# Routing of the first batch in single steps, gate weights and ranks at other places, and 24 identity turns

**Trace summary.** The page is one execution under the profiler, slowest core; times in us unless marked ns, Lnnn a source line. Parts: engine busy times, 40 slices in busy tenths (PEclk is TensorE's granted clock), DMA queues, the critical chain, the costliest instruction groups (busy, mean ns, idle before and its releaser), DMA issues.

```text
span 960.8 us, 16616 instructions
## 1 busy us (share of the span) xinstructions
PE 918.4 (96%) x5115; PEld 759.3 (79%) x5116; DVE 448.7 (47%) x866; ACT 364.0 (38%) x795; POOL 506.0 (53%) x633
## 2 busy tenths in 40 slices
PE   5999999999999799999999999998799999999997
PEld 4888888877776588788888888887688878887886
DVE  5787888878886654522222222222443333433222
ACT  3677777787666222122222222221222222222221
POOL 5656777777771459959859191968871000000000
PEclk9899999999999899999999999999899999999999
DMA  9432332532200547685844243436322010001001
GB/s 207 125 80 43 71 64 76 150 86 43 50 21 37 172 153 242 210 310 202 269 167 165 97 149 114 136 135 222 123 72 59 23 45 23 23 1 44 1 1 44
DMA packets 102292, 102.19 MB, mean 106 GB/s; under 512 B 69712, under 2 KB 69712, under 8 KB 101712
## 3 DMA queue, kind: packets, MB, share of 16 engines
q1 hardware_dynamic: 90400, 73.27, 25.5%
q0 software_dynamic: 4480, 14.68, 5.0%
q10 hardware_dynamic: 7344, 13.37, 3.9%
HBM read 78.50 MB, written 22.81 MB: 105 GB/s over the span
## 4 chain that ended last, share of the span: by engine, by line
PE 85%; DVE 5%; POOL 4%; issue 3%; ACT 2%; DMA 1%; ACTq 0%; DVEq 0%; POOLq 0%; SPq 0%
PE o_ps L1379 7%; PE sc_ps L1331 6%; PE pt_ps L1368 6%; PE d_ps L1630 5%; PE d_ps L1632 5%; PE d_ps L1631 5%; PE y_ps L1493 4%; PE y_ps L1494 4%; PE y_ps L1495 4%; PE g_ps L1607 4%; PE g_ps L1609 4%; PE h_ps L1454 4%; PE g_ps L1608 4%; PE h_ps L1456 4%; PE h_ps L1455 4%
## 5 line engine op out<-in xcount | busy, mean ns | idle before, releaser
L589 POOL TENSOR_TENSOR w<-w_raw,w 128x1024 fp32r<-128x1024 f32 x72 | 172.5, 2396 | 6.0
L1107 DVE TENSOR_TENSOR ht_lo<-ht_ps,ht_hi 128x512 fp32r<-128x512 f32 x56 | 36.2, 686 | 213.0 <-ACT ht_hi L828 213.0
L503 POOL TENSOR_SCALAR w<-w_raw 128x1024 fp32r<-128x1024 f32 (+1 forms) x88 | 87.2, 990 | 76.2 <-PE y_ps L1495 61.0
L745 ACT ACTIVATE probs<-sc_ps,stats 128x768 f32<-128x768 f32 x96 | 95.3, 993 | 20.5 <-DVE stats L929 19.9
L927 DVE TENSOR_REDUCE one_max<-sc_ps 128x1 f32<-128x768 f32 x96 | 92.0, 958 | 7.0 <-PE sc_ps L1331 4.2
L1368 PE MATMUL pt_ps<-ident,probs 128*128 128x128 f32 x576 | 89.6, 277 | 5.1 <-DVE turned_p L955 4.0
L1454 PE MATMUL h_ps<-w,xt_hi 128*128 (+1 forms) x224 | 91.5, 408 | 2.7 <-issue 2.1
L1493 PE MATMUL y_ps<-w,ht_hi 128*128 (+1 forms) x224 | 87.4, 390 | 2.5 <-DVE ht_lo L1107 2.5
L1331 PE MATMUL sc_ps<-k,q 128*128 128x384 f32 x384 | 86.1, 346 | 3.2 <-ACT probs L745 3.2
L833 ACT ACTIVATE y_sb<-y_ps 128x512 f32<-128x512 f32 x28 | 16.7, 598 | 190.5 <-PE y_ps L1495 190.5
L1456 PE MATMUL h_ps<-w,xt_lo 128*128 (+1 forms) x224 | 88.9, 397 | 0.0
(11 more groups left out here) (240 smaller groups left out, 1833.5 us busy)
## 6 DMA issues: line engine op xcount, KB each, us to landing
w_raw<-in_moe_w SPq DMA_DIRECT2D x32, 1024.0 KB, 5.2
y_slots<-y_sb ACTq DMA_DIRECT2D x28, 256.0 KB, 2.0
x_slots<-x_sb SPq DMA_DIRECT2D x27, 256.0 KB, 3.1
k_in<-in_k SPq DMA_DIRECT2D x32, 192.0 KB, 3.1
q_in<-in_q SPq DMA_DIRECT2D x32, 192.0 KB, 3.9
xg<-x_slots ACTq DMA_DIRECT2D x23, 256.0 KB, 3.1
w_raw<-in_moe_w_in SPq DMA_DIRECT2D x4, 1024.0 KB, 4.7
w_raw<-in_moe_w_out SPq DMA_DIRECT2D x4, 1024.0 KB, 5.2
```

The costliest lines, as they stand in the source:

```text
L589: G.tensor_tensor(lo, src, hi.bitcast(F32), ALU.subtract).then_inc(w_sem, 1)
```

**Timings so far.**

| | before |
|---|---|
| time, median of 3 | 960.52 us |
| the profiled execution's own time | 962.49 us |
| its span | 960.8 us |
| TensorE busy | 918.4 us (96%) |
| VectorE busy | 448.7 us (47%) |
| ScalarE busy | 364.0 us (38%) |
| GpSimd busy | 506.0 us (53%) |
| chain that ended last | TensorE 85%, VectorE 5%, GpSimd 4%, issue 3%, ScalarE 2%, DMA 1% |
| mean granted TensorE clock | 0.987 |

**Task.**

```python
# attention: 2 batches, 8 heads, 768 positions, head size 64
mask = q_bucket[:, :, :, None] == k_bucket[:, :, None, :]      # signs of q @ proj and k @ proj, 6 bits
scores = np.where(mask, scale * q @ k.T, -1e9)
attn = exp(scores - max) / (sum + 1e-09)
x = (attn @ v) laid out as 1536 tokens x 512

# mixture of 8 experts, the best 2 for each token (D 512, F 1024)
noisy = x @ w_gate + log1p(exp(x @ w_noise)) * noise
top2 = the two best of 8;  top2_w = softmax of their logits
out[token] += top2_w * (relu(x[token] @ w1[e]) @ w2[e])        # for each chosen e

# dense block (D 512, F 2048)
h = x @ w_in;  g = h - tanh(h);  return g @ w_out
```

**Patch.** In the loop, batch 0's routing is laid out over single steps, numbered `n` from the start of iteration `LIST_FROM`: two tiles' best eight in a step, one tile's indices in a step, one tile's lane marks of the first list in a step. The first places are summed in step 20 (was 14), the first list in step 29 (was 19), and its gather is issued in step 30 (was 20), without the wait for it in GpSimd's loop. The lane numbers of batch 0 are worked out behind the loop, and marked ahead of batch 1's routing. The gate weights are made ahead of the list of the tiles from `EARLY` on, and GpSimd's wait before it gathers tiles 5 and 6 counts that list as the third of `routed`. On TensorE the second half of tile 0's first product stands ahead of the last ranks, 24 identity turns into an unused bank stand ahead of the first tiles' list, and the turns of tiles 1 and 2 stand inside and behind tile 0's second product. The tile `lane0_h` lies at another place in memory, and a semaphore is new.

```diff
                         pool.wait_ge(zero_fill, 16 * (SLOT_TILES - 2 * N // P))
-                    if isinstance(it, int) and (it, r) == (LIST_FROM + 1, 8):
+                    if isinstance(it, int) and (it, r) == (LIST_FROM + 2, 6):
                         pool.wait_ge(rows_first, 16)
...
                         gather_x(first_rows(0), 0, x_rows[0:S]).then_inc(xg_first[0], 16)
-                    if isinstance(it, int) and (it, r) == (LIST_FROM + 1, 10):
-                        pool.wait_ge(xg_first[0], 16)
             over_heads(pool, body)
...
                     split_piece(1, c, half)
-            pool.wait_ge(routed, 4)
+            pool.wait_ge(routed, 3)
             G.iota(tail_lanes[:], pattern=[[1, 2 * P]], base=0, channel_multiplier=0, allow_small_or_imprecise_dtypes=True).then_inc(tail_consts, 1)
...
-            def noisy_logits(b):
+            def noise_part(b):
                 ts = slice(b * NT, (b + 1) * NT)
...
                 link(V.tensor_tensor(noisy[:, ts], soft[:, ts], noise_sb[:, ts], ALU.mult))
+            def logit_part(b):
+                ts = slice(b * NT, (b + 1) * NT)
                 link(V.tensor_tensor(noisy[:, ts], lg[:, ts, 0:E], noisy[:, ts], ALU.add))
-            def best(b):
-                for t in range(b * NT, (b + 1) * NT):
+            def best(first, end):
+                for t in range(first, end):
                     ins = V.max(top8[:, t, :], noisy[:, t, :])
-                    (link if t % NT == NT - 1 else inner)(ins)
+                    (link if t == end - 1 else inner)(ins)
...
-            def choices(b):
+            def index_values(b):
                 ts = slice(b * NT, (b + 1) * NT)
                 link(V.tensor_copy(idxf[:, ts], idx8[:, ts, 0:2]))
-                if b == 1:
-                    V.tensor_tensor(gap[:], top8[:, :, 1], top8[:, :, 0], ALU.subtract).then_inc(gap_sem, 1)
-                for c in range(2):
-                    link(V.tensor_tensor(pick[:, c, ts], iota_e[:].rearrange("p (o e) -> p o e", o=1).to_broadcast([P, NT, E]),
-                                         idxf[:, ts, c:c + 1].to_broadcast([P, NT, E]), ALU.is_equal))
+            def pick_choice(b, c):
+                ts = slice(b * NT, (b + 1) * NT)
+                link(V.tensor_tensor(pick[:, c, ts], iota_e[:].rearrange("p (o e) -> p o e", o=1).to_broadcast([P, NT, E]),
+                                     idxf[:, ts, c:c + 1].to_broadcast([P, NT, E]), ALU.is_equal))
+            def add_choices(b):
+                ts = slice(b * NT, (b + 1) * NT)
                 V.tensor_tensor(both[:].rearrange("p (t e) -> p t e", e=E)[:, ts], pick[:, 0, ts], pick[:, 1, ts], ALU.add).then_inc(both_sem, 1)
...
-            def first_list(it, r):
-                at = (it - LIST_FROM, r)
-                if at == (0, 4):
+            def first_list(n):
+                if n == 4:
                     dve.wait_ge(route_in, 80)
...
                     dve.wait_ge(token_consts, 1)
-                    noisy_logits(0)
-                elif at == (0, 6):
-                    best(0)
-                elif at == (0, 8):
-                    best_index(0, NT // 2)
-                elif at == (0, 10):
-                    best_index(NT // 2, NT)
-                elif at == (1, 0):
-                    choices(0)
-                elif at == (1, 4):
+                    noise_part(0)
+                elif n == 5:
+                    logit_part(0)
+                elif n in (6, 7, 8):
+                    best(2 * (n - 6), 2 * (n - 6) + 2)
+                elif 9 <= n < 9 + NT:
+                    best_index(n - 9, n - 8)
+                elif n == 15:
+                    index_values(0)
+                elif n in (16, 17):
+                    pick_choice(0, n - 16)
+                elif n == 18:
+                    add_choices(0)
+                elif n == 21:
                     link(V.scalar_tensor_tensor(key0[:], both[:, 0:NT * E].rearrange("p (t e) -> p t e", e=E)[:, :, 0], -8.0 * P,
                                                 place0[:, 0:NT * E].rearrange("p (t e) -> p t e", e=E)[:, :, 0], ALU.mult, ALU.add))
-                    first_lanes(0)
-                elif at == (1, 5):
-                    first_lanes(1)
-                elif at == (1, 10):
-                    link(V.tensor_tensor(picked0[:], pick[:, :, 0:NT, :].rearrange("p c t e -> p c (t e)"),
-                                         place0[:, 0:NT * E].rearrange("p (o n) -> p o n", o=1).to_broadcast([P, 2, NT * E]), ALU.mult))
-                    link(V.tensor_reduce(slot0_f[:], picked0[:].rearrange("p c (t e) -> p (c t) e", e=E), AX.X, ALU.add))
-                elif at == (2, 0):
-                    link(V.tensor_copy(slot0_u[:], slot0_f[:]))
-                    link(V.tensor_scalar(lane0_u[:], slot0_u[:], P - 1, None, ALU.bitwise_and))
-                    link(V.tensor_copy(lane0_h[:].rearrange("p c t -> p (c t)"), lane0_u[:]))
-                elif it == LIST_FROM + 2 and r in (2, 4, 6, 8):
-                    n = (r - 2) // 2
-                    mark_lanes(n // 2, n % 2 * (NT // 2), NT // 2, lane0_h[:, n // 2, n % 2 * (NT // 2):(n % 2 + 1) * (NT // 2)])
-                elif at == (2, 10):
-                    link(V.tensor_scalar(short0[:], place0[:, NT * E:NT * E + 1], 9.0 * P, -1.0, ALU.min, ALU.mult))
-                    V.tensor_scalar(gap_rows[0:1, NT:TT + 1, 0:1].rearrange("p t e -> p (t e)"), short0[0:1, 0:1].to_broadcast([1, NT + 1]),
-                                    9.0 * P, None, ALU.add).then_inc(gap_set, 1)
-            def first_lanes(half):
-                ts = slice(half * (NT // 2), (half + 1) * (NT // 2))
-                V.tensor_tensor(lane_hot[:, TT + NT:][:, ts], lanes[:].rearrange("p (o k) -> p o k", o=1).to_broadcast([P, NT // 2, P]),
-                                key0[:, ts].rearrange("p (j o) -> p j o", o=1).to_broadcast([P, NT // 2, P]), ALU.is_equal).then_inc(first_hot, 1)
-            def first_sums(it, r):
-                at = (it - LIST_FROM, r)
-                if at == (1, 2):
-                    dve.wait_ge(scored, 12 * it + r + 3)
+                elif 22 <= n < 22 + NT:
+                    t = n - 22
+                    V.tensor_tensor(lane_hot[:, TT + NT + t, :], lanes[:], key0[:, t:t + 1].to_broadcast([P, P]), ALU.is_equal).then_inc(first_hot, 1)
+            def first_sums(n, r):
+                if n == 20:
+                    dve.wait_ge(scored, 12 * LIST_FROM + n + 3)
                     link(V.tensor_scalar(place0[:], sc_ps[:, r % 2, 0, HALF:HALF + BLOCKS], 8.0 * P, None, ALU.add))
-                elif at == (1, 7):
-                    dve.wait_ge(scored, 12 * it + r + 3)
+                elif n == 29:
+                    dve.wait_ge(scored, 12 * LIST_FROM + n + 3)
                     V.tensor_copy(slot_token[:, 0:1], sc_ps[:, r % 2, 0, HALF:HALF + 1]).then_inc(first_listed, 1)
+            def lanes_of_first_batch():
+                link(V.tensor_scalar(short0[:], place0[:, NT * E:NT * E + 1], 9.0 * P, -1.0, ALU.min, ALU.mult))
+                V.tensor_scalar(gap_rows[0:1, NT:TT + 1, 0:1].rearrange("p t e -> p (t e)"), short0[0:1, 0:1].to_broadcast([1, NT + 1]),
+                                9.0 * P, None, ALU.add).then_inc(gap_set, 1)
+                link(V.tensor_tensor(picked0[:], pick[:, :, 0:NT, :].rearrange("p c t e -> p c (t e)"),
+                                     place0[:, 0:NT * E].rearrange("p (o n) -> p o n", o=1).to_broadcast([P, 2, NT * E]), ALU.mult))
+                link(V.tensor_reduce(slot0_f[:], picked0[:].rearrange("p c (t e) -> p (c t) e", e=E), AX.X, ALU.add))
+                link(V.tensor_copy(slot0_u[:], slot0_f[:]))
+                link(V.tensor_scalar(lane0_u[:], slot0_u[:], P - 1, None, ALU.bitwise_and))
+                link(V.tensor_copy(lane0_h[:].rearrange("p c t -> p (c t)"), lane0_u[:]))
...
                     if isinstance(it, int):
-                        first_sums(it, r)
+                        first_sums(g - 12 * LIST_FROM, r)
                     if not (last and r >= 10):
...
                     if isinstance(it, int):
-                        first_list(it, r)
+                        first_list(g - 12 * LIST_FROM)
             over_heads(dve, body)
+            lanes_of_first_batch()
             row_sums(PAIRS - 1, 10)
...
-            noisy_logits(1)
-            best(1)
+            for c in range(2):
+                mark_lanes(c, 0, NT, lane0_h[:, c, :])
+            noise_part(1)
+            logit_part(1)
+            best(NT, TT)
             best_index(NT, TT)
-            choices(1)
+            index_values(1)
+            V.tensor_tensor(gap[:], top8[:, :, 1], top8[:, :, 0], ALU.subtract).then_inc(gap_sem, 1)
+            for c in range(2):
+                pick_choice(1, c)
+            add_choices(1)
...
             V.tensor_copy(tile_expert[:], expert_f[:]).then_inc(routed, 1)
-            mark_tiles(EARLY, SLOT_TILES)
-            dve.wait_ge(token_sem, 2)
```

(35 more changed lines are left out.)

**Estimate beforehand.** The prediction took TensorE to bound the kernel. From 960.5 us it took 2.2 us for the attention loop and 0.3 us for GpSimd's earlier start, giving 958.0 us, with a range of 955.5 to 960.8 us.

**Effect.** Change in run time: -0.41%.

The changed kernel took 958.2 us, the median of 20 runs (955.21 to 960.19), against 961.54 us for the kernel before in 20 runs beside it. The ratio is 0.9959 (95% interval 0.995 to 0.9969), so a gain of 0.41%, some 3.3 to 3.9 us. The profiled execution took 957.97 us with a span of 956.2 us; before, the span was 960.8 us.

The account below looks back on a forecast made before the run.

Parts of the forecast that it names:

- predicted to give 2.2 us: Attention loop: routing spread thinner, lane numbers and marks taken out, gives back 2 to 2.5 us, 2.2 in the sum.
- its ceiling of 3.2 us: Attention loop: TensorE's idle time in two later stretches with batch 0's routing, 2.19 and 0.99 us, the most to regain.
- The 3.8 us of waits for VectorE's copy: Attention loop: probability turns wait 3.8 us in seven pieces for VectorE's copy, called of the idle time's size.
- the last ranks 0.4 us later: Between the phases: ranks come about 0.4 us later because half of tile 0's first product moves ahead of them.
- hidden in the wait for the lane marks: Between the phases: the 24 turns should fit in the time in which the lane marks are awaited.
- the first gathered tiles' list within 0.3 us of where it was: Between the phases: this list comes out within 0.3 us of its earlier time.
- TensorE 2 to 3 us ahead: Between the phases: TensorE reaches tile 1 some 2 to 3 us sooner.
- the lead would be lost at expert 2's weights: Experts: TensorE's lead is mostly lost, becoming a longer wait for a next expert's weights, 0.58 us before.
- where 0.3 us were predicted: GpSimd's chain to the weights: going on from the list saves 0.56 us, less about 0.2 for the late list.
- the clock would fall behind the longer wait: At the 392 us wait for weights, only in the slower case: the clock falls too, for another 1.5 us.
- its way to a slower kernel: Low clock during the 24 turns, weights 1.5 us later, clock falling at 392 us, loop giving only 1 us: 962.2 us.

**Why the prediction was right in sign and size, and which of its terms were not.**

The prediction was 958.0 us, and 958.2 us was measured. Its terms were less exact than its sum, and part of the agreement is luck. The prediction took 2.5 us off 960.5 us; beside the changed kernel the kernel before took 961.54 us, so the gain was 3.3 us between the medians, and 3.9 us by the ratio.

The main cause of the gain is the routing of the first batch (batch 0) in the attention loop, which the change lays out over single steps and in part moves behind the loop. It was predicted to give 2.2 us and gave 3.74 us in the profiled pair. With this part of the change alone the kernel took 957.13 us against 962.19, the whole gain; with everything else of the change and the loop as before it took 961.93 us against 962.19, none. Inside the loop, VectorE's added operations in one step delay the copy of the turned probabilities for which TensorE waits; that wait fell from 3.8 to 1.2 us, and TensorE's idle time from the last step ahead of the routing to the last step of attention from 5.60 to 2.79 us. The two halves overlap: laying the operations out over single steps gives 3.27 us alone, taking batch 0's lane numbers and marks out of the loop 1.75 us alone. The step of the prediction that was mis-sized is its ceiling of 3.2 us, the idle time of TensorE between 227 and 299 us. It left out the window before, 191 to 227 us, in which TensorE idled 2.42 us (1.37 us after the change) and the routing had already begun, at 215.9 us: by 229.65 us of the kernel before, 1.99 of the 3.74 us had been gained. (1.38 of the 2.42 us are a wait for ScalarE's `o_sb`, ahead of the routing, which the change leaves.) The 3.8 us of waits for VectorE's copy, which the prediction called of the same size as its 3.2 us, were the nearer measure.

Between attention and the experts the prediction had the last ranks 0.4 us later (measured 0.46), the 24 new turns (transposes against the identity) hidden in the wait for the lane marks (TensorE still waits 0.67 and 0.34 us behind them), the first gathered tiles' list within 0.3 us of where it was (0.18 us earlier), and TensorE 2 to 3 us ahead. It was 3.72 us ahead at tile 4's output. All of these are counted against the end of the loop. Some 1.7 of the 3.72 us fit a stretch of low clock that the trace before has from 334.3 to 337.7 us and the one after hasn't.

That the lead would be lost at expert 2's weights was right, and it is the second lesson of this case. The wait there grew from 0.58 to 3.47 us. GpSimd brought the weights 0.83 us earlier against the loop's end, where 0.3 us were predicted: 0.56 us by not waiting for the gates, 0.18 us by the earlier list, and the last 0.09 us, on balance, in its own work. In three other kernels in which GpSimd goes on from the list it was 0.34 to 1.25 us, so this term isn't sharper than that.

Two losses behind that wait are not in the prediction's sum. That the clock would fall behind the longer wait, for 1.5 us, stood only in its way to a slower kernel: it fell, for 3.4 us, which fits 1.60 us of lost time. That VectorE's tail marks would come too late for TensorE, by 1.38 us, stood nowhere. With these the changed stretch up to tile 6 gives 3.74 + 0.83 - 1.60 - 1.58 = 1.4 us in the profiled pair. A further 1.11 us came at the passage to the dense block, where TensorE's wait was 3.54 us and not 5.22, for a cause that isn't shown, and 2.00 us from the start of the kernel, where nothing is changed and the profiled execution before had the longer stretch of low clock. So the sum was met by terms that offset each other: from the start of the routing on, the pair gives 2.5 us, as predicted, but the loop gave 1.5 us more, the weights 0.5 us and the passage 1.1 us, and the two losses took 3.2 us.

The low stretch near the start, within or just behind TensorE's wait of some 3 us for ScalarE's probabilities, differs from trace to trace though the code up to there is the same: 10.2 us in the kernel before and in the one with the routing laid out alone, 6.8 us in the one with 24 further turns, 3.4 us in the changed kernel. With one trace for each kernel this can't be told wholly from the change: all three with the loop bunched (the kernel before, the part behind the loop alone, the lane numbers out alone) have 10.2 us, and of the five with it laid out only one has.

The 24 turns, by themselves, do nothing for the time that can be told: without them the kernel took 958.62 us against 962.19 (ratio 0.9963, interval 0.9945 to 0.9981; with them 0.9959, 0.995 to 0.9969). They stand in time in which TensorE would wait 3.28 us for VectorE. In the one trace without them the clock was low for 6.8 us behind that wait and not for 3.4, and what TensorE thereby lost was made up at the wait for the weights, which was 2.23 us and not 3.47.

What stays open is whether a kernel that keeps the lead from being lost would be faster. With 24 further turns put into the wait for the weights it took 956.9 us against 962.19 (ratio 0.9938, interval 0.9918 to 0.9958), but the clock fell in its trace all the same, and its better time can't be put down to the turns. Its trace differs from the changed kernel's by tail marks that came in time (1.4 us) and by 3.4 us less of low clock at the passage to the dense block (1.6 us).

**What to carry to other kernels.**

Work that is slipped into a full loop is cheaper in small pieces, one to a step: laying some two dozen short operations out over single steps gave 3.27 us back with all of the work still in the loop. How much work there is counts too: moving one block of it behind the loop gave 1.75 us alone, and both together 3.74 us. Before an engine is sped up between two phases, look for the next wait that ends by another engine's chain, here some 60 us later: there the lead was lost, and no run here moved that chain. And measure against the start of unchanged code: 2.0 of the 4.5 us between these two profiles were there before the first changed instruction.

**What the runs showed of the hardware.**

Small VectorE operations took 6 to 13 times as long while GpSimd split weights. Three gate operations, at 337 to 343 us in the kernel before, and GpSimd's splits beside them:

```profile
337.29 2.27 DVE L1177 TENSOR_SCALAR tail_i<-slot_u 128x8 uint32<-128x8 uint32 x1
339.59 0.98 DVE L1178 CAST tail_at<-tail_i 128x8 f32<-128x8 uint32 x1
340.61 2.44 DVE L1179 SCALAR_TENSOR_TENSOR tail_w<-slot_f,tail_cut,gate_w 128x8 f32<-128x8 f32 x1
```

```profile
337.13 2.40 POOL L589 TENSOR_TENSOR w<-w_raw,w 128x1024 fp32r<-128x1024 f32 x1
339.50 1.05 POOL L503 TENSOR_SCALAR w<-w_raw 128x1024 fp32r<-128x1024 f32 x1
340.63 2.40 POOL L589 TENSOR_TENSOR w<-w_raw,w 128x1024 fp32r<-128x1024 f32 x1
```

and in the changed kernel, at 319.8 to 320.5 us, when GpSimd only issues gathers:

```profile
319.83 0.17 DVE L1178 TENSOR_SCALAR tail_i<-slot_u 128x8 uint32<-128x8 uint32 x1
320.03 0.17 DVE L1179 CAST tail_at<-tail_i 128x8 f32<-128x8 uint32 x1
320.24 0.23 DVE L1180 SCALAR_TENSOR_TENSOR tail_w<-slot_f,tail_cut,gate_w 128x8 f32<-128x8 f32 x1
```

Each of the VectorE operations before ends within 0.04 us of the end of the GpSimd operation beside it. The Trainium skill, "SBUF — State Buffer", section "Who interferes with whom", says that a VectorE instruction with two SBUF inputs contends with a GpSimd instruction that reads SBUF, and one in a two-port mode with GpSimd at large, the later one being blocked until the other has ended. The traces agree for the third gate operation, which reads two tensors in SBUF; in which mode the other two ran, no run shows. They agree for the tail marks too: the three operations in tile 5's step took 6.17 us in the changed kernel (2.47, 1.14 and 2.56), where each lies beside a GpSimd operation of nearly the same length, and 4.38 us in the kernel with the loop's part alone:

```profile
392.77 0.66 DVE L1217 TENSOR_SCALAR x_sb<-tail_lanes,tail_at,tail_w 128x256 f32<-128x256 f16 x1
393.35 1.14 DVE L1217 TENSOR_SCALAR tail_other<-tail_lanes,tail_at,tail_w 128x256 f32<-128x256 f16 x1
394.52 2.58 DVE L1220 TENSOR_TENSOR x_sb<-x_sb,tail_other 128x256 f32<-128x256 f32 x1
```

The clock behind a wait isn't the same in every trace. Behind waits of TensorE of 3.28, 3.47 and 5.27 us it fell (for 6.8, 3.4 and 6.8 us), behind one of 2.23 us it did not, and behind 24 turns with waits of 0.30 and 2.05 us about them it fell too. Between attention and the experts the changed kernel's clock was low for 3.4 us, from 318.3 us; in the kernel with 24 further turns, whose code is the same up to 379 us, it was not low there at all.
